# First product of the first layer for 1,536 of 2,304 tokens by Strassen's seven products, with two element-wise jobs moved to GpSimd

## The chip, the cores and the metric

One core of a Trainium2 chip runs the whole program. The time is the device time of one execution in microseconds (us), taken as the median of several runs. Besides it there is one profiled execution of each kernel, in which the start and the length of every instruction are recorded.

## The reference, cut to what matters

```python
# retention attention: q, k, v are (4, 8, 576, 64)
scores = scale * np.matmul(q, k.transpose(0, 1, 3, 2))
attn = np.matmul(scores * Dmat, v)                     # -> x (2304, 512)
h = x @ w_in                                           # first layer: 512 -> 2048
g = np.where(h >= 1, h, np.where(h <= -1, 0.0, (h + 1) ** 2 / 4))
x = g @ w_out                                          # 2048 -> 512
a = x @ w_a                                            # second layer: 512 -> 1536
b = x @ w_b
out = a * b @ w_out2                                   # 1536 -> 512
```

All data are float32. Each matrix operand of the two layers is split into a rounded "high" part and a "low" remainder, and each product is three matmuls: high by high, high by low, low by high.

## The kernel before, in words

Each engine has its own written-out instruction list; semaphores tie the lists together. There are three stages.

**Attention** (16 units of two heads). TensorE, VectorE and ScalarE work on a unit; GpSimd multiplies keys and queries by decays (L389, L396, L400) and does nothing after this stage. The SP queue loads the units and then the first-layer weights.

**First layer**, dense. The tokens are cut in tiles of 512, 512, 256, 512 and 512 columns (`WIDTHS`). For each tile and each of the 16 blocks of 128 hidden features, `hidden(t, f)` makes h with 12 matmuls (L477 to L479) and `project(t, f)` adds the block's share of the output with 12 more (L494 to L496), two blocks behind. All weights of this layer lie in SBUF. The gate of a block is two ReLUs on ScalarE (L893, L895), a sum and a product on VectorE (L717, L720), the rounding on ScalarE (L904) and the low part on VectorE (L726). Beside the dense tiles, in steps listed in `prep_steps`, the seven weight operands for the second layer are prepared: `block_sums` (four sums, VectorE), `round_ops` (ScalarE), `split_ops` (VectorE), and the SP queue stores the result in DRAM (`w2_ops`).

**Second layer**, with Strassen's scheme in Winograd's form. Tokens are taken 768 at a time (`SUPER`, two halves of 384) and there are 12 steps for each 768 tokens, 36 in all (`STEPS2`). In step u TensorE runs seven products P1 to P7, each of six 384-column matmuls (L523, L525, L527). Their order is P1(u), P2(u), P7(u-1), then the shares of the output product (`rows`, L546 to L548), then P5(u), P4(u-1), P6(u), P3(u). P1, P6 and P5 are copied out by ScalarE and added back by VectorE (u1, u2, p5; a0, a1, b1). `rows` runs 5 steps behind (`LAG`), so steps 0 to 4 have no shares; later steps have three, 18 matmuls of 512 columns. VectorE multiplies a by b (`prod1` L763, `prod0` L781, the latter after P4), ScalarE rounds the products (`ph`, L946 and L957) and VectorE makes the low parts (`pl`, L784 and L798). The seven weight operands of a step are one load of 1,792 KB into one of three buffers (`wop`, `load_ops`, L327). At each change of the 768 tokens seven input operands are made from x (`round_op` on ScalarE L857, `split_op` L667 and `difference` L681 on VectorE).

The hand-written order inside a step is what the change rewrites. These lines of the second layer's ScalarE list after its P5 copy are an example of the order that counts:

```python
act.wait_ge(prod0_ready, u)
nc.scalar.activation(ph[g][:, 0:HALF], prod0[:, :], ACT.Copy).then_inc(ph0_ready, 1)
for v in outs_split(u):
    round_out(v)
```

## Time and profile before

| | us |
|---|---|
| median of 3 runs (881.54 to 882.55) | 881.57 |
| the profiled execution | 882.61 |
| its span, first to last instruction | 880.1 |
| TensorE busy in the span | 870.2 |
| VectorE, ScalarE, GpSimd busy | 479.8, 334.6, 37.0 |

The span is 2.5 us shorter than the profiled execution's own time, which holds start and end of the program too. TensorE's matmuls overlap in the records (each is longer than the distance to the next), so its speed is read from the distance between starts, and not from the mean length of one.

### The profile page before, as it was taken

How to read it: one execution, taken by the hardware profiler on the slowest of the kernel's cores; microseconds unless marked ns; L12 is line 12 of the kernel's file. 1: busy time of each engine (PE TensorE's matmuls, PEld its weight loads, DVE VectorE, ACT ScalarE, POOL GpSimd, SP SyncE). 2: the span in 40 equal slices, each digit the busy share in tenths (PEclk: the TensorE clock that was granted, in tenths of full speed). 3: DMA queues.
4: the chain of work that ended last, by engine and by line, in shares of the span. 5: the costliest groups of instructions: out<-in, count | busy, mean ns of one | idle time of the engine just before them, and what ended most of it. 6: DMA issues, size and time to landing. Idle time of an engine off the chain costs nothing.

```text
span 880.1 us, 13001 instructions
## 1 busy us (share of the span) xinstructions
PE 870.2 (99%) x5232; PEld 777.0 (88%) x5232; DVE 479.8 (55%) x829; ACT 334.6 (38%) x598; POOL 37.0 (4%) x54
## 2 busy tenths in 40 slices
PE   7999999999999999999999999999999999999998
PEld 6998888888899888888889999999999999999996
DVE  4686665555656755665653533574433574534443
ACT  1235554444445544444443333342233242223220
POOL 4660000000000000000000000000000000000000
PEclk9999999999999999999999999999999999999999
DMA  9996000223232123222335644545454845454622
GB/s 344 329 348 264 1 0 1 79 111 116 111 123 108 54 107 119 111 112 105 118 149 189 243 168 184 198 157 200 150 198 157 284 159 215 168 216 168 227 60 72
DMA packets 33451, 136.89 MB, mean 156 GB/s; under 512 B 2672, under 2 KB 13424, under 8 KB 28784
## 3 DMA queue, kind: packets, MB, share of 16 engines
q1 hardware_dynamic: 33248, 135.87, 42.0%
q8 instruction: 41, 0.67, 0.3%
q10 hardware_dynamic: 144, 0.20, 0.1%
q14 instruction: 18, 0.15, 0.0%
HBM read 109.32 MB, written 26.74 MB: 155 GB/s over the span
## 4 chain that ended last, share of the span: by engine, by line
PE 97%; DMA 1%; SPq 1%; DVE 0%; ACT 0%; issue 0%; POOL 0%; POOLq 0%; DVEq 0%; ACTq 0%
PE score_b L523 6%; PE score_b L527 6%; PE score_b L525 6%; PE score_a L527 4%; PE score_a L523 4%; PE score_a L525 4%; PE score_a L477 4%; PE kv_b L494 4%; PE kv_b L496 4%; PE score_a L479 4%; PE ret_b L496 4%; PE score_b L479 4%; PE score_a L478 4%; PE kv_b L495 4%; PE score_b L477 4%; PE ret_b L495 4%
## 5 line engine op out<-in xcount | busy, mean ns | idle before, releaser
L717 DVE TENSOR_TENSOR gate_w<-relu_s,relu_r 128x512 f32<-128x512 f32 (+1 forms) x80 | 51.0, 638 | 97.2 <-ACT relu_r L895 97.1
L523 PE MATMUL score_b<-xop_hi,wop 128*128 128x384 f32 x288 | 96.8, 336 | 0.1
L527 PE MATMUL score_b<-xop_hi,wop 128*128 128x384 f32 x288 | 96.7, 336 | 0.0
L525 PE MATMUL score_b<-xop_lo,wop 128*128 128x384 f32 x288 | 96.5, 335 | 0.0
L904 ACT ACTIVATE gh<-gated 128x512 fp32r<-128x512 f32 (+1 forms) x80 | 47.2, 590 | 105.9 <-DVE gated L720 105.9
L726 DVE TENSOR_TENSOR gl<-gated,gh 128x512 fp32r<-128x512 f32 (+1 forms) x80 | 51.1, 639 | 50.8 <-ACT gh L904 50.6
L523 PE MATMUL score_a<-xop_hi,wop 128*128 128x384 f32 x216 | 72.2, 334 | 0.0
L527 PE MATMUL score_a<-xop_hi,wop 128*128 128x384 f32 x216 | 72.2, 334 | 0.0
L525 PE MATMUL score_a<-xop_lo,wop 128*128 128x384 f32 x216 | 72.2, 334 | 0.0
L954 ACT ACTIVATE p<-score_b 128x384 f32<-128x384 f32 x36 | 17.7, 490 | 105.3 <-PE score_b L527 105.3
L523 PEld LDWEIGHTS score_b<-xop_hi,wop 128*128 128x128 f32 x288 | 54.1, 188 | 2.0 <-ACT p L954 0.4
L946 ACT ACTIVATE ph<-prod 128x384 fp32r<-128x384 f32 x36 | 18.9, 526 | 96.4 <-DVE prod L763 96.4
L525 PEld LDWEIGHTS score_b<-xop_lo,wop 128*128 128x128 f32 x288 | 54.1, 188 | 1.3
L527 PEld LDWEIGHTS score_b<-xop_hi,wop 128*128 128x128 f32 x288 | 54.0, 188 | 0.0
L720 DVE SCALAR_TENSOR_TENSOR gated<-relu_s,gate_w 128x512 f32<-128x512 f32 (+1 forms) x80 | 51.1, 638 | 2.7
L781 DVE TENSOR_TENSOR prod<-score_a,a 128x384 f32<-128x384 f32 x18 | 10.0, 557 | 72.6 <-PE score_a L527 72.6
L893 ACT ACTIVATE relu_s<-score_a,half 128x512 f32<-128x512 f32 (+1 forms) x40 | 25.8, 646 | 55.4 <-PE score_a L479 55.4
L781 DVE TENSOR_TENSOR prod<-score_b,a 128x384 f32<-128x384 f32 x18 | 10.0, 557 | 64.5 <-PE score_b L527 64.5
L477 PE MATMUL score_a<-xh,w1a 128*128 128x512 f32 (+1 forms) x120 | 44.4, 370 | 0.0
L478 PE MATMUL score_a<-xl,w1a 128*128 128x512 f32 (+1 forms) x120 | 44.2, 368 | 0.0
L479 PE MATMUL score_a<-xh,w1a 128*128 128x512 f32 (+1 forms) x120 | 44.1, 368 | 0.0
L548 PE MATMUL kv_b<-wo_hi,pl 128*128 128x512 f32 x112 | 43.9, 392 | 0.0
(129 smaller groups left out, 2144.1 us busy)
## 6 DMA issues: line engine op xcount, KB each, us to landing
wop<-w_ops SPq DMA_DIRECT2D x36, 1792.0 KB, 7.2
w_ops<-op_hi SPq DMA_DIRECT2D x12, 896.0 KB, 4.7
w_ops<-op_lo SPq DMA_DIRECT2D x12, 896.0 KB, 6.5
kq<-k_q SPq DMA_DIRECT2D x16, 576.0 KB, 6.2
wo_raw<-w_out SPq DMA_DIRECT2D x9, 1024.0 KB, 9.6
kvt<-kv_tok SPq DMA_DIRECT2D x16, 512.0 KB, 5.7
ab_raw<-w_ab SPq DMA_DIRECT2D x12, 512.0 KB, 3.7
w1a_raw<-w SPq DMA_DIRECT2D x10, 512.0 KB, 10.1
```

Source lines behind the costliest of these rows:

```text
L477: pe.matmul(o, w1_slab(f, 0)[:, at], xh[:, k, 0:WIDTHS[t]], start=(k == 0), stop=False)
L478: pe.matmul(o, w1_slab(f, 0)[:, at], xl[:, k, 0:WIDTHS[t]], start=False, stop=False)
L479: mm = pe.matmul(o, w1_slab(f, 1)[:, at], xh[:, k, 0:WIDTHS[t]], start=False, stop=(k == KT - 1))
L495: pe.matmul(o, w1_slab(f, 0)[:, at], gl[:, f % RING, 0:WIDTHS[t]], start=False, stop=False)
L496: mm = pe.matmul(o, w1_slab(f, 1)[:, at], gh[:, f % RING, 0:WIDTHS[t]], start=False, stop=(f == NF1 - 1))
L523: pe.matmul(o, w[:, 0, at], xop_hi[b][:, k, :], start=(start and k == 0), stop=False, skip_group_check=True)
L525: pe.matmul(o, w[:, 0, at], xop_lo[b][:, k, :], start=False, stop=False, skip_group_check=True)
L527: mm = pe.matmul(o, w[:, 1, at], xop_hi[b][:, k, :], start=False, stop=(k == 1), skip_group_check=True)
L717: nc.vector.tensor_tensor(gate_w[:, 0:WIDTHS[t]], relu_s[:, 0:WIDTHS[t]], relu_r[:, 0:WIDTHS[t]], ALU.add).then_inc(gatew_ready, 1)
L720: nc.vector.scalar_tensor_tensor(out=gated[:, 0:WIDTHS[t]], in0=relu_s[:, 0:WIDTHS[t]], scalar=1.0, in1=gate_w[:, 0:WIDTHS[t]], op0=ALU.mi ...
L726: nc.vector.tensor_tensor(gl[:, f % RING, 0:WIDTHS[t]], gated[:, 0:WIDTHS[t]], raw(gh[:, f % RING, 0:WIDTHS[t]]), ALU.subtract).then_inc(g ...
L904: nc.scalar.activation(gh[:, f % RING, 0:WIDTHS[t]], gated[:, 0:WIDTHS[t]], ACT.Copy).then_inc(gh_ready, 1)
```

## The change

**First layer.** The token tiles of the dense form become two of 384 (`WIDTHS`), which cover 768 tokens. The other 1,536 tokens get their first product by seven products in 16 new steps (`V1`), 8 for each 768 tokens, with two feature blocks in a step. The steps of both layers are now one numbering, v = 0 to 51 (`V`): v 0 to 15 are the first layer's, v 16 to 51 the second layer's (u = v - 16). The output product of these tokens stays dense: `chunk` (12 matmuls of 384 columns), four in each of the steps 3 to 18, two after P7 and two after P4. The gate now works on quarters of 384 columns: one ReLU (ScalarE, `gate_relu`), two operations on VectorE (`gate_sum`), the rounding (ScalarE, `gate_high`), and the low part on **GpSimd** (`low_parts`).

**Weights.** The first layer's weight operands are stored in DRAM during the dense tiles (`store_slabs`, `store_s`), with the four sums on **GpSimd** and the rounding and splitting at new `prep_steps`, and are loaded again step by step. The second layer's preparation leaves the dense tiles: operands u+1 are made in SBUF during step u for the first 768 tokens (`second_sums` on **GpSimd**, `round_ops`, `split_ops` in two parts), used from there, and stored for the later loads.

The diff, cut to its core:

```diff
-TC = 512
-WIDTHS = (TC, TC, TC // 2, TC, TC)
+TC = 384
+WIDTHS = (TC, TC)
+V1 = (NS - 1) * NF1 // 2
+V = V1 + NS * NF2
+TILES = tuple(range(1, NS)) + tuple(range(NS))
+FIRST = tuple(j * NF1 // 2 for j in range(NS - 1)) + tuple(V1 + j * NF2 for j in range(NS))
-W1A = 10
+W1A = 12
-        prep_steps = {(1, 1): 0, (1, 5): 1, (1, 9): 2, (1, 13): 3, (2, 2): 4, (2, 8): 5,
-                      (3, 1): 6, (3, 5): 7, (3, 9): 8, (3, 13): 9, (4, 1): 10, (4, 5): 11}
+        prep_steps = {(0, 10): 0, (0, 12): 1, (0, 14): 2, (1, 0): 3, (1, 2): 4, (1, 4): 5, (1, 6): 6,
+                      (1, 8): 7}
...
         SP queue
+            for p in range(NF1 // 2):
+                load_s(p)
+                store_slabs(p)
+                if p:
+                    store_s(p - 1)
...
         GpSimd
+            def second_sums(u):
+                v = V1 + u
+                pool.wait_ge(ab_loaded, 16 * (u + 1))
+                pool.wait_ge(p4_done, v - WBUF + 1)
...
+                sums(a11, a12, a21, a22, *[o[:, (3 + i) * AW:(4 + i) * AW] for i in range(4)], sums_ready, u)
+            def low_parts(p, i):
...
+                pool.wait_ge(gh1_ready, 4 * p + i + 1)
+                nc.gpsimd.tensor_tensor(pl[at][:, half], g[:, :], raw(ph[at][:, half]),
+                                        ALU.subtract).then_inc(gl1_ready, 1)
+            for v in range(1, V1 + NF2):
+                if v <= V1:
+                    low_parts(v - 1, 0)
+                    low_parts(v - 1, 1)
+                if 0 <= v + 1 - V1 < NF2:
+                    second_sums(v + 1 - V1)
+                if v <= V1:
+                    low_parts(v - 1, 2)
+                    low_parts(v - 1, 3)
...
         TensorE, in step(v) before P1
+                    if v < 2:
+                        pe.wait_ge(relu_ready, 2 * (NF1 * NT - 3 + 2 * v))
+                    elif u < 2:
+                        pe.wait_ge(g_ready, 4 * (v - 2) + 4)
+                    else:
+                        pe.wait_ge(prod0_ready, u - 1)
+                    if 0 <= u < NF2:
+                        pe.wait_ge(op_lo_ready, 2 * u + 2)
+                    else:
+                        pe.wait_ge(wop_loaded[v % WBUF], 16 * loads_of(v))
...
         VectorE
+            def gate_sum(p, i):
+                s = [prod1, prod0, prod0, prod1][i]
+                h = [a0[p % 2][:, :], a1[:, :], b1[:, :], main_b[p % 2]][i]
+                o = [a0[p % 2], a1, b1, prod1][i]
+                dve.wait_ge(s_ready, 4 * p + i + 1)
+                nc.vector.scalar_tensor_tensor(out=s[:, :], in0=s[:, :], scalar=1.0, in1=s[:, :], op0=ALU.min,
+                                               op1=ALU.mult).then_inc(v_ready, 1)
+                dve.wait_ge(v_ready, 4 * p + i + 1)
+                nc.vector.tensor_tensor(o[:, :], h, s[:, :], ALU.max).then_inc(g_ready, 1)
...
         VectorE, in step(v) after prod0 and the first low part
+                if 0 <= u + 1 < NF2:
+                    split_ops(u + 1, 1)
+                add_chunks(v, 1)
...
         ScalarE, in step(v)
+                if gated_before:
+                    gate_relu(v - 1, 0)
+                    gate_relu(v - 1, 1)
...
+                    nc.scalar.activation(u_sum[:, :], main_b[v % 2], ACT.Copy).then_inc(u1_copied, 1)
+                if gated_before:
+                    gate_high(v - 1, 0)
+                    gate_high(v - 1, 1)
+                if 0 <= u + 1 < NF2:
+                    round_ops(u + 1, 0)
+                if gated_before:
+                    gate_relu(v - 1, 2)
+                    gate_high(v - 1, 2)
...
+                    nc.scalar.activation(p5[:, :], p5_b, ACT.Copy).then_inc(p5_copied, 1)
+                if gated_before:
+                    gate_relu(v - 1, 3)
+                    gate_high(v - 1, 3)
+                elif v:
+                    act.wait_ge(prod0_ready, u)
+                    nc.scalar.activation(ph[g][:, 0:HALF], prod0[:, :], ACT.Copy).then_inc(ph0_ready, 1)
+                if 0 <= u + 1 < NF2:
+                    round_ops(u + 1, 1)
...
+                    nc.scalar.activation(u_sum[:, :], main_b[v % 2], ACT.Copy).then_inc(u2_copied, 1)
```

`split_ops` is unchanged in size: part 0 is 768 columns (the operands of P1, P2 and P4), part 1 is 1,024 (those of P5, P6, P7 and P3), and `op_lo_ready` rises by one after each.

## Rows read from the trace of the kernel before

**Rows 1.** Page, part 1 (busy us, share, instructions) and part 2 (40 slices).

```profile
PE 870.2 (99%) x5232; PEld 777.0 (88%) x5232; DVE 479.8 (55%) x829; ACT 334.6 (38%) x598; POOL 37.0 (4%) x54
...
DMA  9996000223232123222335644545454845454622
```

**Rows 2.** Waits of TensorE (us in total, times, longest), both queues.

```profile
PE score_b L415 <- DMA kq<-k_q: 5.6, 1, 5.6
...
PEld score_b L523 <- ACT p L954: 0.4, 1, 0.4
```

**Rows 3.** Windows by stage: us, busy and count by engine, granted clock, DMA share, GB/s.

```profile
72.36:461.60 389.24, 389.20 (x1898) 329.94 (x1898) 234.72 (x360) 188.81 (x307) 0.00 (x0) 1.00 0.25 96
461.60:477.00 15.40, 15.30 (x84) 14.47 (x83) 4.91 (x9) 4.64 (x10) 0.00 (x0) 1.00 0.47 154
...
19.00:72.36 53.36, 53.09 (x975) 48.63 (x972) 38.33 (x99) 17.15 (x36) 29.71 (x39) 1.00 0.94 339
```

**Rows 4.** Timeline, two hidden blocks a dense step apart, and the stage's end.

```profile
151.31 0.39 PE L477 MATMUL score_a<-xh,w1a 128*128 128x512 f32 x1
...
156.75 0.39 PE L477 MATMUL score_a<-xh,w1a 128*128 128x512 f32 x1
...
461.59 0.33 PE L523 MATMUL score_a<-xop_hi,wop 128*128 128x384 f32 x1
```

**Rows 5.** Timeline, P5 to P3 of one second-layer step.

```profile
597.77 0.33 PE L523 MATMUL score_b<-xop_hi,wop 128*128 128x384 f32 x1
...
598.83 0.33 PE L523 MATMUL score_a<-xop_hi,wop 128*128 128x384 f32 x1
...
599.87 0.33 PE L523 MATMUL score_b<-xop_hi,wop 128*128 128x384 f32 x1
...
600.07 0.56 DVE L781 TENSOR_TENSOR prod<-score_a,a 128x384 f32<-128x384 f32 x1 [4.92 <-PE score_a L527]
...
600.66 0.53 ACT L957 ACTIVATE ph<-prod 128x384 fp32r<-128x384 f32 x1 [1.08 <-DVE prod L781]
```

**Rows 6.** Timeline, one operation ready behind another.

```profile
589.24 0.53 ACT L957 ACTIVATE ph<-prod 128x384 fp32r<-128x384 f32 x1 [1.08 <-DVE prod L781]
...
589.67 0.61 ACT L862 ACTIVATE wo_hi<-wo_raw 128x512 fp32r<-128x512 f32 x1
```

**Rows 7.** Lines by form, VectorE: busy us, mean ns, idle before.

```profile
L763 DVE TENSOR_TENSOR prod<-a,b 128x384 f32<-128x384 f32 x36 | 20.1, 558 | 3.8
...
L667 DVE TENSOR_TENSOR xop_lo<-x_all,xop_hi 128x768 fp32r<-128x768 f32 x21 | 19.9, 954 | 0.8 <-ACT xop_hi L857 0.6
...
L660 DVE TENSOR_TENSOR op_lo<-op_sum,op_hi 128x1024 fp32r<-128x1024 f32 x12 | 14.7, 1226 | 0.0
...
L657 DVE TENSOR_TENSOR op_lo<-ab_raw,op_hi 128x768 fp32r<-128x768 f32 x12 | 11.5, 958 | 1.0 <-ACT op_hi L840 0.6
...
L759 DVE TENSOR_TENSOR b<-score_b,p 128x384 f32<-128x384 f32 x18 | 10.0, 557 | 6.0 <-PE score_b L527 5.8
```

**Rows 8.** Lines by form, ScalarE.

```profile
L957 ACT ACTIVATE ph<-prod 128x384 fp32r<-128x384 f32 x36 | 19.0, 526 | 39.0 <-DVE prod L781 39.0
...
L954 ACT ACTIVATE p<-score_b 128x384 f32<-128x384 f32 x36 | 17.7, 490 | 105.3 <-PE score_b L527 105.3
...
L842 ACT ACTIVATE op_hi<-op_sum 128x1024 fp32r<-128x1024 f32 x12 | 12.5, 1043 | 0.0
```

**Rows 9.** Timeline, GpSimd and VectorE late in attention.

```profile
48.62 0.87 POOL L396 TENSOR_TENSOR qd<-kq,decays 128x384 f32<-128x384 f32 x1 [1.60 <-PE ret_b L459]
...
63.51 1.70 POOL L396 TENSOR_TENSOR qd<-kq,decays 128x384 f32<-128x384 f32 x1 [1.12 <-PE ret_b L459]
...
63.26 1.23 DVE L638 TENSOR_TENSOR w1a<-w1a_raw,w1a 128x1024 fp32r<-128x1024 f32 x1 [0.27 <-ACT w1a L834]
```

**Rows 10.** Page, part 6: issues, KB each, us to landing.

```profile
wop<-w_ops SPq DMA_DIRECT2D x36, 1792.0 KB, 7.2
...
ab_raw<-w_ab SPq DMA_DIRECT2D x12, 512.0 KB, 3.7
```

More of the change, by code:

```diff
@@ L116, in build @@
             w1b = blocks("w1b", NF1 - W1A, W1, first)
-            ab_raw = sb("ab_raw", [P, 4 * AW], F32, first)
-            op_hi = sb("op_hi", [P, WOP], F32R, first)
+            s_raw = [sb(f"s_raw{i}", [P, 2, DM], F32, first) for i in range(2)]
             with ExitStack() as s:
-                op_sum = sb("op_sum", [P, WOP], F32, s)
-            op_lo = sb("op_lo", [P, WOP], F32R, first)
+                s_sum = low_halves("s_sum", 2, 4 * AW, s)
+            s_op = blocks("s_op", 2, 4 * AW, first)
         with ExitStack() as second:
+            prod0 = sb("prod0", [P, HALF], F32, second)
+            prod1 = sb("prod1", [P, HALF], F32, second)
+            a1 = sb("a1", [P, HALF], F32, second)
+            b1 = sb("b1", [P, HALF], F32, second)
             wo_hi = [sb(f"wo_hi{i}", [P, GROUP, DM], F32R, second) for i in range(2)]
@@ L136, in build @@
                 xop_lo.append(sb(f"xop_lo{i}", [P, 2, HALF], F32R, second))
-            wop = [sb(f"wop{i}", [P, 2, WOP], F32R, second) for i in range(WBUF)]
+            with ExitStack() as s:
+                wop_sum = low_halves("wop_sum", WBUF, WOP, s)
+            wop = blocks("wop", WBUF, WOP, second)
             ph, pl = [], []
@@ L529, in product, with chunk @@
                 return mm
+            def chunk(n):
+                q, half, m = n // 8, n // 4 % 2, n % 4
+                pe.wait_ge(gl1_ready, 8 * q + 8)
+                pe.wait_ge(wo_loaded[q % 2], 32 * (q // 2 + 1))
+                if n < 4:
+                    pe.wait_ge(y_copied, KT * NT)
+                else:
+                    pe.wait_ge(rows_out[n % 4], n // 4)
+                o, at, tokens = y_b[n % 4][:, 0:HALF], slice(m * P, (m + 1) * P), slice(half * HALF, (half + 1) * HALF)
+                for i in range(GROUP):
+                    hi, lo = ph[(GROUP * q + i) % GBUF][:, tokens], pl[(GROUP * q + i) % GBUF][:, tokens]
+                    w_hi, w_lo = wo_hi[q % 2][:, i, at], wo_lo[q % 2][:, i, at]
+                    pe.matmul(o, w_hi, hi, start=(i == 0), stop=False)
+                    pe.matmul(o, w_hi, lo, start=False, stop=False)
+                    mm = pe.matmul(o, w_lo, hi, start=False, stop=(i == GROUP - 1))
+                mm.then_inc(rows_done, 1)
             def rows(n, half):
@@ L571, in step2 @@
-                for n, half in mine:
-                    rows(n, half)
-                if u < STEPS2:
-                    if u == 0:
+                    pe.wait_ge(u2_copied, v)
+                    product(7, v - 1, main_b[(v - 1) % 2], False).then_inc(p7_done, 1)
+                for n in chunks(v, 0):
+                    chunk(n)
+                if u >= 0:
+                    for n, half in slots(u):
+                        rows(n, half)
+                if v < V:
+                    if v == 0:
@@ L590, in _ @@
+            for v in range(V + 1):
+                step(v)
             for n, half in slots(STEPS2 + 1):
@@ L681, in difference, with move @@
                 nc.vector.tensor_tensor(o, x, y, ALU.subtract).then_inc(t_ready, 1)
+            def move(v, place):
+                for j, kind, i in moves(v, place):
+                    if kind == "op":
+                        split_op(j, i)
+                    else:
+                        difference(j, i)
             def split_out(u):
@@ L799, in step2 @@
                                             ALU.subtract).then_inc(pl_ready, 1)
[L800 to L806 removed]
+                move(v, 2)
+            for v in range(V + 1):
+                step(v)
             add_rows(STEPS2, 2)
@@ new lines, in _, with gate_relu @@
+                    if (t, f) in prep_steps:
+                        round_s(prep_steps[t, f])
+                    if t == NT - 1 and 9 <= f < 9 + OPS:
+                        round_op(0, f - 9)
+            def gate_relu(p, i):
+                s = [prod1, prod0, prod0, prod1][i]
+                h = [a0[p % 2][:, :], a1[:, :], b1[:, :], main_b[p % 2]][i]
+                act.wait_ge([a0_ready, a1_ready, b1_ready, p4_done][i], p + 1)
+                if p and i < 2:
+                    act.wait_ge(gl1_ready, 4 * p)
+                elif i >= 2:
+                    act.wait_ge(g_ready, 4 * p + 2)
+                    if i == 3:
+                        act.wait_ge(gl1_ready, 4 * p)
+                nc.scalar.activation(s[:, :], h, ACT.Relu, bias=half[:, 0:1], scale=0.5).then_inc(s_ready, 1)
@@ L973, in _ @@
+                move(v, 2)
+            for v in range(V + 1):
+                step(v)
             copy_rows(STEPS2, 2)
```

543 lines of the change are left out of this document (327 added, 216 removed).

## Prediction, on record before the change was run

> **What bounds the kernel now.** I read the page first. TensorE is busy 870.2 of 880.1 us, every other engine has half its time free, and the DMA slices are nearly idle in the stretch where the first layer runs [rows 1]. The waits say where TensorE's missing 10 us are: 5.6 us for the first keys, and inside the two layers one wait of 0.4 us, behind ScalarE's P5 copy in the second layer's second step [rows 2]. The windows confirm it: 389.20 of 389.24 us busy in the dense stage, granted clock 1.00 [rows 3]. So the kernel takes as long as TensorE's list does, fewer columns are worth their full time, and any wait the new order brings is paid in full.
>
> **Matmul prices.** A dense step of 24 matmuls of 512 columns takes 156.75 - 151.31 = 5.44 us, 0.2267 us each [rows 4]. P4 of six 384-column matmuls takes 599.87 - 598.83 = 1.04 us, 0.1733 us each [rows 5]. The difference is 128 columns in 0.0533 us, 2.4 columns per ns, so each matmul costs its columns and 13.3 ns more. That makes 0.120 us at 256 columns. The dense window agrees: it holds all but two blocks of 12, 1,512 x 0.2267 + 384 x 0.120 = 388.9 against 389.2 us [rows 3].
>
> **The columns removed.** Before: 1,536 x 0.2267 + 384 x 0.120 = 394.3 us. After: dense part 2 x 16 x 24 = 768 matmuls, 16 steps x 42 = 672, 64 chunks x 12 = 768, together 2,208 x 0.1733 = 382.7 us. Seven products instead of eight save 96 matmuls of 384 (16.6 us); the narrower tiles give 5.0 us back in per-matmul cost. Net **-11.6 us**, and -0.3 for the measured excess of 0.3 us over the formula. The 0.4 us wait also goes: its step now has chunks and a gate around it, or is another step. **-12.3 us** in all.
>
> **Dense tiles.** A dense step shrinks from 5.44 to 24 x 0.1733 = 4.16 us. ScalarE per block: two ReLUs, a rounding, two VectorE operations to wait for; some 2.7 us at 384 columns, and 1.0 more where a weight block is rounded [rows 8]: 3.7 of 4.16. VectorE: 3 x 0.56 + 1.23 = 2.9 [rows 7]. A block's low part is needed four half-steps (8.3 us) after its h, and the chain takes 3.3. The new prep steps add 1.04 and 1.23 us in every second step and eat one to two of the 5 us spare. The split of tile 1's x is the closest: ready some 0.4 us before its matmuls. I cost all this at nothing; without that cover it would be some 0.5 us per late step.
>
> **The queues.** Out of the dense stage go 12 loads of 512 KB and 24 stores of 896 KB. In come 8 loads of 512, 16 + 16 slab stores of 512, 512 and 256, and 8 stores of 1,024 KB. From f = 10 on each prep step releases 1,024 + 512 + 1,792 KB = 3.4 MB on SP every 8.3 us; the attention stage moved 339 GB/s at 0.94 DMA share [rows 3], so one such batch takes 10.0 us. After five batches the queue is 8 us late; `round_s` of the last pair is due 16.6 us after its release. Just covered; a miss stops ScalarE and then the gate. In the steps, 36 loads of 1,792 KB become 40 (7.2 us each [rows 10], in steps of 7.3 to 15.6) and 16 output slabs of 1,024 KB join: 1.8 + 2.1 MB against 15.6 us. No wait. Twelve ab loads of 3.7 us [rows 10] and the 12 stores now lie in steps 15 to 28; in steps 19 and 20, the shortest, ab still lands about 1 us before ScalarE asks.
>
> **The gate in the first-layer steps.** With chunks a step is 7 x 1.04 + 4 x 2.08 = 15.6 us. VectorE has eight gate operations, three sums and up to four adds (15 x 0.56 = 8.4), ScalarE eleven to thirteen of 0.5 to 0.58. From step 3 on it hides. Steps 1 and 2 have no chunks: 7.28 us of TensorE over a chain that ScalarE's order makes serial. I followed it with 0.56 and 0.53 us per operation, 0.2 us from a product's end to VectorE [rows 5], 0.05 to 0.1 us between engines, and 0.43 to 0.48 us pitch where an operation is ready behind another [rows 6]. From P1(1)'s start in step 1: a1 ready 0.8, gate 0 and 1 on VectorE to 2.9, a0 and b1 to 3.85, ReLU 2 to 4.4, gate 2 to 5.6, rounding 2, then two copies of y on ScalarE, and only then the P5 copy, done at 7.5. P3 could have started at 6.24: 1.3 us wait. ReLU 3 and gate 3 follow, P1(2) needs them: 0.6 more. Step 2 starts behind GpSimd's low part and the u2 copy: P4 waits 1.1 for b1, P3 0.65, P1(3) 0.6. Sum **+4.5 us** (ends 2 and 7: each term half or half again). After that TensorE's 4.16 us of chunks catches everything up.
>
> **The new hand-over.** P1(v) of the steps with u = 0 to 11 waits for `op_lo_ready` 2u + 2, both halves of its operands, though P1 reads only the first half. The second half is rounded on ScalarE behind `ph0`, which waits for `prod0`, which waits for P4 of the step before. Counted from P4's end: prod0 starts at 0.20 and ends 0.76 [rows 5], ph0 starts at 0.80, `round_ops` part 1 starts 0.43 later [rows 6] and takes 1.04 [rows 8] to 2.27, `split_ops` part 1 runs 2.32 to 3.55 [rows 7], TensorE starts at 3.6. Behind P4 it has only P6 and P3, 2.08 us. It waits **1.5 us**, and 0.1 for the first weights. In v = 15 to 18 two chunks (4.16 us) lie between P4 and P6 and cover it. In v = 19 to 26 nothing does (the rows come before P5): eight waits, 8 x 1.6 = **+12.8 us**. Ends: 8 x 1.2 if engines hand over at once, 8 x 2.2 if a low part or a row add slips in. Behind P1 wait P2, P7 and the rows; nothing else becomes late.
>
> **Steps 15 and 16.** They hold the operands of the next 768 tokens (five operations of 0.95 on VectorE in 15), four gates, four adds and a split of 0.96 and 1.23: 15.35 us of VectorE in 15.6. Operands 0 are ready about 0.2 us before P1(16). Nothing, if GpSimd leaves VectorE alone.
>
> **GpSimd.** No row shows a low part there. The nearest is a product of 384 columns in 0.87 us [rows 9]; I take 0.9 for a low part and 0.6 for a sum, four of each at most per step: 6 us, hidden. But late in attention the same product took 1.70 us: it started at 63.51, inside VectorE's w1 split of 63.26 to 64.49, which reads two SBUF operands, and it ended 0.72 after it [rows 9]. The two cannot run at once. That it also works the other way, VectorE held by GpSimd, no row shows. If it does: up to three holds of 0.9 in steps 1 and 2, up to 4.3 in step 15 (two low parts, four sums) less 0.2 spare, up to 3.4 in step 16: 10.2 us at most, nothing at least. One row speaks for a lock, so I take a quarter, **+2.5 us**.
> The Trainium skill, "SBUF — State Buffer", section "Who interferes with whom", says that a VectorE instruction with two SBUF inputs and a GpSimd instruction that reads SBUF exclude each other for a whole instruction, whichever is first; the trace's 1.70 for 0.87 agrees in the one direction. By that rule alone, every collision paid, the sum would be that of rival 1, 897 us, and not 889.
>
> **The sum.** -12.3 + 4.5 + 12.8 + 2.5 = +7.5 us. On the profiled execution: 882.6 (span 880.1 and 2.5 around it) + 7.5 = 890.1. The median of the runs is 1.0 lower, so **889.1 us**.
>
> **Rivals.**
> 1. GpSimd's lock in full: every collision above is paid, -12.3 + 4.5 + 12.8 + 10.2 = +15.2, **897 us**. For it: the 1.70 row. Against it: the holds need GpSimd first, and most VectorE gate work lies between them.
> 2. The stores fall behind in the dense stage: `round_s` of pairs 6 and 7 waits, or the operands of step 0 wait for the slabs. Five us late less what the gate spares, on top of the forecast: **893 us**. For it: 3.4 MB per 8.3 us against 339 GB/s. Against it: the first two pairs leave early.
> 3. The hand-over costs nothing: the second halves are ready before P3 ends, in all eight steps. It decides where the chain from P4 to the split stays under 2.08 us. Then -12.3 + 4.5 + 1 = -6.8, **875 us**, faster. For it: nothing but my reading of one list's order; if VectorE and ScalarE reached those operations earlier than P4 lets them, I have misread it.
> 4. Something between: hand-over waits of half a us, no lock: -12.3 + 4.5 + 4 to 8, **878 to 882 us**.
>
> **How the numbers follow.** Differences under 0.2% (1.8 us) cannot be told from no change. Forecast 0.60, rival 1 0.14, rival 2 0.11, rival 3 0.07, rival 4 0.08 (0.05 of it within 0.2%). Faster 0.10, same 0.05, slower 0.85. Range: terms at their low ends (2, 9.6, 0) give 881 and at their high ends (7, 17.6, 10.2) 904; both at once is unlikely. I take 884 to 897, which leaves out rivals 3 and 4 and the extremes.
>
> **What would show it.** In the profile after: a 384-column matmul every 0.173 us everywhere in the first layer; TensorE waits of about 1.6 us, eight of them, on VectorE's `op_lo` split, one before each P1 of v = 20 to 27 and none before 16 to 19; waits on the P5 copy and on gates in steps 1 and 2 only; GpSimd near 0.9 us per low part, and gaps before VectorE's gate operations if the lock works both ways. The prediction is wrong if the `op_lo` waits are absent, if TensorE waits in steps 3 to 14, or if the dense tiles show waits of more than 2 us.

## The result and the profile after

The changed kernel takes **898.0 us** (897.44 to 899.2, four runs) against 881.59 for the kernel before on the same chip: ratio 1.0185, 95% interval 1.0168 to 1.0203. The forecast was 889.1, its range 884 to 897. The direction was right and the time lies 1.0 us above the range. The span of the profiled execution is 897.4 us, 17.3 more than before, where the forecast had +7.5.

The page of the kernel after, part 1 (beside [rows 1]):

```profile
PE 864.2 (96%) x5520; PEld 825.6 (92%) x5520; DVE 516.6 (58%) x873; ACT 349.0 (39%) x650; POOL 186.7 (21%) x198
```

TensorE's busy time fell by 6.0 us and the span rose by 17.3, so the loss lies in waits. Its waits (beside [rows 2]; us in total, times, longest):

```profile
PE score_b L684 <- DVE wop L843: 7.3, 5, 1.7
PE score_a L684 <- DVE wop L843: 6.0, 4, 1.7
PE score_b L576 <- DMA kq<-k_q: 5.2, 1, 5.2
PE score_a L638 <- DVE xl L820: 2.8, 1, 2.8
PE score_a L684 <- issue: 2.7, 1, 2.7
PE score_b L684 <- ACT p L1230: 1.6, 2, 1.2
PE score_b L684 <- DVE b L971: 1.1, 1, 1.1
```

L684 is a product's first matmul, `wop L843` the low part of the four sums (`split_ops` part 1), `xl L820` the low part of a dense tile's x. The longest, 5.2 us, is the first load, as before. By stage (beside [rows 3]; dense tiles, steps 1 and 2, steps 3 to 15, steps 16 to 26, the rest):

```profile
72.35:206.80 134.45, 131.53 (x749) 130.06 (x746) 99.30 (x133) 75.65 (x129) 34.52 (x32) 0.99 0.72 261
206.80:233.40 26.60, 23.15 (x128) 21.53 (x127) 13.91 (x26) 12.26 (x26) 7.55 (x7) 1.00 0.65 251
233.38:439.19 205.81, 203.08 (x1170) 202.78 (x1171) 115.74 (x198) 92.29 (x175) 60.81 (x57) 1.00 0.47 171
439.19:584.78 145.59, 132.24 (x714) 125.17 (x715) 90.41 (x134) 58.73 (x103) 47.45 (x48) 1.00 0.53 202
584.78:893.20 308.42, 308.39 (x1601) 285.97 (x1602) 150.31 (x262) 90.49 (x179) 0.00 (x0) 1.00 0.51 181
```

Read the first two numbers of each row against each other: after GpSimd's last operation (fifth row) TensorE loses nothing, in the first, second and fourth rows it loses 2.9, 3.5 and 13.4 us. (A matmul's record is 0.33 us long and the next starts after 0.17, so each wait shows 0.16 shorter here than by the starts, which I use below.) The third row loses 2.7, all of it just before its end; its 1,170 matmuls at 0.1733 us are 202.8 us, and with that wait 205.7 of the 205.8.

**The eight hand-overs.** One of them, from the timeline of the kernel after (prod0 waited for P4; then its rounding, `round_ops`, `split_ops`, and P1):

```profile
492.83 0.56 DVE L994 TENSOR_TENSOR prod<-score_a,a 128x384 f32<-128x384 f32 x1
...
493.42 0.53 ACT L1236 ACTIVATE ph<-prod 128x384 fp32r<-128x384 f32 x1 [0.40 <-DVE prod L994]
...
493.85 1.04 ACT L1065 ACTIVATE wop<-wop_sum 128x1024 fp32r<-128x1024 f32 x1
...
494.54 0.34 PE L688 MATMUL score_b<-xop_hi,wop 128*128 128x384 f32 x1
...
494.93 1.23 DVE L843 TENSOR_TENSOR wop<-wop_sum,wop 128x1024 fp32r<-128x1024 f32 x1 [1.08 <-ACT wop L1065]
...
496.30 0.41 PE L684 MATMUL score_a<-xop_hi,wop 128*128 128x384 f32 x1 [1.43 <-DVE wop L843]
```

TensorE's last matmul before it starts at 494.54 and would be followed at 494.71; P1 starts at 496.30, 1.59 late. There are eight of these, five of 1.59 and three of 1.88 or 1.89, 13.6 us in all, at 496.30 to 584.78, one before each P1 of v = 20 to 27.

**Step 15 into 16.** VectorE and GpSimd in step 15, from the timelines of the two engines:

```profile
425.56 1.12 DVE L946 SCALAR_TENSOR_TENSOR prod<-prod 128x384 f32<-128x384 f32 x1 [0.93 <-ACT prod L1176]
426.72 0.98 DVE L949 TENSOR_TENSOR b<-b,prod 128x384 f32<-128x384 f32 x1
427.62 1.49 DVE L839 TENSOR_TENSOR wop<-ab_raw,wop 128x768 fp32r<-128x768 f32 x1
429.09 3.13 DVE L850 TENSOR_TENSOR xop_lo<-x_all,xop_hi 128x768 fp32r<-128x768 f32 x2
...
437.87 1.23 DVE L843 TENSOR_TENSOR wop<-wop_sum,wop 128x1024 fp32r<-128x1024 f32 x1 [1.60 <-ACT wop L1065]
```

```profile
427.25 1.05 POOL L522 TENSOR_TENSOR wop_sum<-wop_sum,ab_raw 128x256 f32<-128x256 f32 x1
428.37 1.34 POOL L524 TENSOR_TENSOR wop_sum<-ab_raw,wop_sum 128x256 f32<-128x256 f32 x1
429.68 1.73 POOL L551 TENSOR_TENSOR pl<-b,ph 128x384 fp32r<-128x384 f32 x1
436.96 0.99 POOL L551 TENSOR_TENSOR pl<-prod,ph 128x384 fp32r<-128x384 f32 x1 [5.56 <-ACT ph L1185]
```

Each stretched operation takes its own length and what the other engine still had to do on its own. GpSimd's low part takes 0.99 alone (436.96) and 1.73 beside the 768-column split. Its last sum starts at 428.37 behind VectorE's L839, which ends at 429.11, and ends 0.60 us after that. L839 itself was issued at 427.62 under GpSimd's sum of 427.25 and takes 1.49, where its like before takes 0.958 [rows 7]. So VectorE is held by GpSimd as well as the other way round. Step 15's chain comes late at P1(16) by 2.9 us (the wait of 2.7 above, which the profile puts to "issue"; L843's split ends at 439.10 and P1 starts at 439.19), and P1(17) by 1.2.

**Dense tiles.** The same at the change from tile 0 to tile 1. VectorE and GpSimd, then TensorE, then TensorE's windows:

```profile
125.33 1.77 DVE L831 TENSOR_TENSOR s_op<-s_sum,s_op 128x1024 fp32r<-128x1024 f32 x1
127.02 1.09 DVE L914 TENSOR_TENSOR gate_w<-relu_s,relu_r 128x384 f32<-128x384 f32 x1
...
133.34 1.23 DVE L831 TENSOR_TENSOR s_op<-s_sum,s_op 128x1024 fp32r<-128x1024 f32 x1 [0.39 <-ACT s_op L1051]
134.49 4.09 DVE L820 TENSOR_TENSOR xl<-x_all,xh 128x384 fp32r<-128x384 f32 x4
```

```profile
124.50 1.51 POOL L519 TENSOR_TENSOR s_sum<-s_raw 128x256 f32<-128x256 f32 x1 [30.22 <-DMA s_raw<-w]
...
133.89 1.26 POOL L519 TENSOR_TENSOR s_sum<-s_raw 128x256 f32<-128x256 f32 x1 [4.17 <-DMA s_raw<-w]
135.12 1.04 POOL L520 TENSOR_TENSOR s_sum<-s_raw 128x256 f32<-128x256 f32 x1
```

```profile
135.71 0.41 PE L638 MATMUL score_a<-xh,w1a 128*128 128x384 f32 x1 [2.77 <-DVE xl L820]
```

```profile
130.00:135.00 5.00, 2.95 (x17) 2.63 (x16) 3.60 (x6) 3.78 (x9) 1.11 (x1) 1.00 1.02 331
135.00:140.00 5.00, 4.14 (x13) 3.17 (x14) 4.60 (x6) 1.22 (x3) 3.08 (x4) 0.70 1.06 412
```

The four splits of tile 1's x take 4.09 us, about 1.02 each, and alternate with GpSimd's sums of 1.04. The first matmul is 2.9 us late. The next 15 matmuls, up to 140.59, take 4.88 us instead of 2.60: 2.3 us more, of which some 0.7 is waiting for the later splits and 1.6 the clock (both estimates, from the same starts). For the granted clock falls: 0.70 in the window 135 to 140, matmuls 0.32 us apart instead of 0.173 up to 140.4. That is the lower level, 1.2 GHz. With 0.2 later in the tile the dense stage loses 5.4 us.

The hold on the first split explains only 0.5 of the 2.9 us, for TensorE's first matmul needs that split alone. VectorE came to it late: GpSimd's sums of the pair before, from 124.50 on, had already stretched its operations there to 1.77 and 1.09 us, where 1.23 and 0.56 are their lengths alone. These sums start when their load has landed (30.2 and 4.2 us of waiting for `s_raw` above), and in the SP queue that load stands behind the store of an earlier pair. What the lateness is made of, e3 shows below.

### The profile page after: what moved, and what is told of

Same layout as the page of the kernel before. It is cut to its first block, busy times and chain, and to the rows that moved or that the text cites. A ratio compares the mean times of both kernels' runs of the same rounds, so it can differ in the third digit from the quotient of the medians.

```text
span 897.4 us, 14103 instructions
## 1 busy us (share of the span) xinstructions
PE 864.2 (96%) x5520; PEld 825.6 (92%) x5520; DVE 516.6 (58%) x873; ACT 349.0 (39%) x650; POOL 186.7 (21%) x198
## 4 chain that ended last, share of the span: by engine, by line
PE 80%; DVE 11%; ACT 4%; issue 2%; DMA 1%; SPq 1%; POOL 0%; ACTq 0%; DVEq 0%; POOLq 0%
PE score_b L684 7%; PE score_b L688 7%; PE score_b L686 7%; PE score_a L684 5%; PE score_a L688 5%; PE score_a L686 5%; PE kv_b L724 3%; PE kv_b L725 3%; PE kv_b L723 3%; PE ret_b L724 3%; PE ret_b L725 3%; PE ret_b L723 3%; PE ret_b L707 2%; PE ret_b L705 2%; PE kv_b L707 2%; PE kv_b L705 2%
## 5 line engine op out<-in xcount | busy, mean ns | idle before, releaser
L684 PE MATMUL score_b<-xop_hi,wop 128*128 128x384 f32 x416 | 140.3, 337 | 10.5 <-DVE wop L843 7.3
L688 PE MATMUL score_b<-xop_hi,wop 128*128 128x384 f32 x416 | 139.5, 335 | 0.0
L686 PE MATMUL score_b<-xop_lo,wop 128*128 128x384 f32 x416 | 139.3, 335 | 0.0
L684 PE MATMUL score_a<-xop_hi,wop 128*128 128x384 f32 x312 | 104.7, 336 | 9.1 <-DVE wop L843 6.0
L688 PE MATMUL score_a<-xop_hi,wop 128*128 128x384 f32 x312 | 104.2, 334 | 0.0
L684 PEld LDWEIGHTS score_b<-xop_hi,wop 128*128 128x128 f32 x416 | 78.1, 188 | 14.8 <-issue 8.8
L688 PEld LDWEIGHTS score_b<-xop_hi,wop 128*128 128x128 f32 x416 | 78.1, 188 | 0.0
L684 PEld LDWEIGHTS score_a<-xop_hi,wop 128*128 128x128 f32 x312 | 58.6, 188 | 10.8 <-issue 10.2
L946 DVE SCALAR_TENSOR_TENSOR prod<-prod 128x384 f32<-128x384 f32 x64 | 37.7, 589 | 40.2 <-ACT prod L1176 40.2
L551 POOL TENSOR_TENSOR pl<-a,ph 128x384 fp32r<-128x384 f32 x32 | 35.5, 1128 | 112.9 <-ACT ph L1185 112.9
L686 PEld LDWEIGHTS score_a<-xop_lo,wop 128*128 128x128 f32 x312 | 58.6, 188 | 0.0
L688 PEld LDWEIGHTS score_a<-xop_hi,wop 128*128 128x128 f32 x312 | 58.6, 188 | 0.0
L850 DVE TENSOR_TENSOR xop_lo<-x_all,xop_hi 128x768 fp32r<-128x768 f32 x35 | 35.8, 1042 | 14.3 <-ACT xop_hi L1091 14.3
L724 PE MATMUL kv_b<-wo_lo,ph 128*128 128x512 f32 x112 | 43.9, 392 | 0.0
```

The source lines that it names most:

```text
L551: nc.gpsimd.tensor_tensor(pl[at][:, half], g[:, :], raw(ph[at][:, half]), ALU.subtract).then_inc(gl1_ready, 1)
L684: pe.matmul(o, w[:, 0, at], xop_hi[b][:, k, :], start=(start and k == 0), stop=False, skip_group_check=True)
L686: pe.matmul(o, w[:, 0, at], xop_lo[b][:, k, :], start=False, stop=False, skip_group_check=True)
L688: mm = pe.matmul(o, w[:, 1, at], xop_hi[b][:, k, :], start=False, stop=(k == 1), skip_group_check=True)
L724: pe.matmul(o, hi, w_lo, start=False, stop=False)
L850: nc.vector.tensor_tensor(xop_lo[b][:, :, :], x_source(j, i), raw(xop_hi[b][:, :, :]), ALU.subtract).then_inc(xop_ready, 1)
```

## The experiments

The kernel before ran on the same chip beside each of them, and the ratios are to it. "Waits" below are what a matmul's start is late against 0.174 us behind the one before.

### One part undone at a time

**e1_first_half** lets P1 go when the first half of its operands is ready, and asks for the second half before P5, which reads it:

```diff
                     if 0 <= u < NF2:
-                        pe.wait_ge(op_lo_ready, 2 * u + 2)
+                        pe.wait_ge(op_lo_ready, 2 * u + 1)
...
+                    if 0 <= u < NF2:
+                        pe.wait_ge(op_lo_ready, 2 * u + 2)
                     product(5, v, p5_b, True)
```

> The changed kernel with one wait moved: P1 of the steps u = 0 to 11 waits for the first half of its operands only, and the wait for the second half goes ahead of P5. Theory (the eight hand-over waits of 1.6 to 1.9 us, 13.6 us in the trace, come from this wait alone): they vanish, P5 finds its half long ready, and the kernel falls by 12.5 to 14 us, to about 884.5 us. Rival (VectorE's and ScalarE's lists are late as a whole, the wait only shows it): the idle time reappears before P7, P5 or P4 of the same steps, and the kernel falls by less than 5 us. The waits of steps 1, 2, 15 and 16 should stay, though that before P1 of step 16 may shrink.

Measured: 881.93 us (881.26 to 882.59, ten runs), ratio 1.0001 (0.9992 to 1.001). All eight waits are gone, and the two before P1(16) and P1(17) too. Nothing takes their place but 0.3 to 0.7 us at 444.58, 452.43, 569.43 and 579.59. The kernel falls by 16.1 us, more than the 12.5 to 14 expected: I had thought that the waits of steps 15 and 16 would stay, but they too were waits for the second half. The whole loss of the change against no change lay in this one constant; what is left is a draw. Its waits of TensorE:

```profile
PE score_a L638 <- DVE xl L822: 3.1, 2, 2.9
PE score_b L684 <- ACT p L1232: 1.6, 2, 1.2
```

**e2_fill_second** leaves GpSimd's four sums of the second layer's preparation out. Four memsets of the same width stand in their place, which read nothing; the last four operands of a step are then zero.

```diff
-                sums(a11, a12, a21, a22, *[o[:, (3 + i) * AW:(4 + i) * AW] for i in range(4)], sums_ready, u)
+                for i in range(4):
+                    nc.gpsimd.memset(o[:, (3 + i) * AW:(4 + i) * AW], 0.0).then_inc(sums_ready, 1)
```

> The changed kernel with the second layer's four weight sums per step left out: GpSimd writes zeros of the same width instead, so it reads nothing from SBUF there (the last four operands are zero, the rest of the work and its order stay). Theory (VectorE is held by GpSimd's sums in steps 15 and 16): VectorE's operations at that place return from 0.95 to 1.5 us to their lone lengths (0.56 at 384 columns, 0.95 at 768), and the waits before P1 of steps 16 and 17 (2.9 and 1.2 us) fall to under 1 us together; kernel 3 to 4 us faster. Rival (VectorE simply has 15.35 us of work in a 15.6 us step): the waits stay within 0.5 us. The eight hand-over waits stay at 13 to 14 us.

Measured: 893.92 us (893.66 to 894.34), ratio 1.0136 (1.0121 to 1.0152), 4.1 us less than the kernel after. VectorE in the same place of step 15, where the 768-column pair now takes 2.04 and not 3.13:

```profile
424.94 0.56 DVE L947 SCALAR_TENSOR_TENSOR prod<-prod 128x384 f32<-128x384 f32 x1 [0.94 <-ACT prod L1177]
...
426.01 0.95 DVE L840 TENSOR_TENSOR wop<-ab_raw,wop 128x768 fp32r<-128x768 f32 x1
427.48 2.04 DVE L851 TENSOR_TENSOR xop_lo<-x_all,xop_hi 128x768 fp32r<-128x768 f32 x2 [0.52 <-ACT xop_hi L1092]
```

The wait before P1(16) is 0.8 instead of 2.9 and that before P1(17) is gone (3.3 us less), and all eight hand-overs are 1.59, 12.7 us together (0.9 us less). So the hand-over costs 12.7 by its own order, as forecast, and GpSimd's sums cost the other 4.1. The two causes overlap in e1, which removes both.

**e3_fill_first** does the same to the first layer's sums (left out in the same way):

```diff
-                sums(a[:, 0, 0:AW], a[:, 0, AW:], a[:, 1, 0:AW], a[:, 1, AW:],
-                     *[o[:, i * AW:(i + 1) * AW] for i in range(4)], s_sums_ready, p)
+                for i in range(4):
+                    nc.gpsimd.memset(o[:, i * AW:(i + 1) * AW], 0.0).then_inc(s_sums_ready, 1)
```

> The changed kernel with the first layer's four weight sums per pair left out in the same way: GpSimd writes zeros of the same width during the dense tiles. Theory A (GpSimd's sums hold VectorE's gate and split of tile 1's x): the 2.9 us wait before the first matmul of tile 1 falls under 1 us, the stretch of half clock behind it does not occur, and the kernel is 4 to 5 us faster. Theory B (ScalarE's list is late: rounding of a pair right ahead of the x split): the wait falls to 1.5 to 2.5 us only, since ScalarE's own operations keep their lengths. Theory C (the stores are late): the wait stays as it is.

Measured: 893.03 us (892.36 to 895.74), ratio 1.0133 (1.0119 to 1.0147), 5.0 us less. The dense wait is gone entirely and with it the half clock behind it, 5.4 us. VectorE's split of tile 1's x:

```profile
130.12 1.96 DVE L820 TENSOR_TENSOR xl<-x_all,xh 128x384 fp32r<-128x384 f32 x4
```

The dense tiles of this execution start 1.5 us earlier than those of the kernel after (attention, which the edit leaves alone, was that much shorter), so its 130.12 stands for 131.7 there, against 134.49: VectorE was 2.8 us late. It was already 1.5 us late at its split of the first pair (116.54 there, 113.49 here), from GpSimd's sums at 82.7 to 94.3; the sums at 124.50 added the other 1.3. Between them it caught up by only 0.33 us per block, for ScalarE and VectorE wait for each other in turn, and late blocks follow each other 3.83 us apart (VectorE's weight splits in the kernel after at 103.90, 107.73 and 111.56) where TensorE needs 4.16.

But the wait before P1(16), the same 2.7 us as in the kernel after, is now followed by half clock. Its window, where the granted clock stands third from the end, and the matmuls 0.32 us apart:

```profile
430.00:435.00 5.00, 2.73 (x9) 2.76 (x10) 4.05 (x6) 4.25 (x7) 1.00 (x1) 0.65 0.44 178
```

```profile
432.27 0.66 PE L684 MATMUL score_a<-xop_hi,wop 128*128 128x384 f32 x1 [2.74 <-issue]
432.73 0.52 PE L686 MATMUL score_a<-xop_lo,wop 128*128 128x384 f32 x1
433.05 0.52 PE L688 MATMUL score_a<-xop_hi,wop 128*128 128x384 f32 x1
```

Here half clock lasts twice as long, to 438.4, and costs 2.9 us by the starts of the matmuls. So 5.4 us left the dense stage and 2.9 came back here in the profiled execution; the wait before P1(17), 1.2 us, was gone with it.

**e4_tiles384** changes only the tiles of the kernel before, to measure the price of narrower matmuls:

```diff
-WIDTHS = (TC, TC, TC // 2, TC, TC)
+WIDTHS = (384,) * 6
```

> The kernel before with one edit: six token tiles of 384 columns in the dense first layer instead of 512, 512, 256, 512, 512; same columns, 2,304 matmuls instead of 1,920. Theory (each matmul costs its columns and 13.3 ns): 2,304 x 0.1733 = 399.3 against 394.3 us, 5.0 us slower, 0 to 1 us more for one more tile boundary. Rival (cost goes by columns alone): no difference. If the boundary by itself is what costs (VectorE's split of the next tile's x), waits of TensorE appear before the first matmuls of the tiles.

Measured: 886.61 us (886.47 to 887.38), +4.9, ratio 1.0057 (1.0044 to 1.0069). The price per matmul is right to within the two waits of 0.3 us before a tile's first matmul (198.16 and 331.70), which the 4.9 holds too.

### What would make the change pay

All of these contain e1's edit. **e5_prep_early** prepares the weights at blocks 7, 9 and 11 of tile 0 and away from the change of tile:

```diff
-        prep_steps = {(0, 10): 0, (0, 12): 1, (0, 14): 2, (1, 0): 3, (1, 2): 4, (1, 4): 5, (1, 6): 6,
-                      (1, 8): 7}
+        prep_steps = {(0, 7): 0, (0, 9): 1, (0, 11): 2, (1, 1): 3, (1, 3): 4, (1, 5): 5, (1, 7): 6,
+                      (1, 9): 7}
```

> The kernel with the moved wait (881.9 us) and one more edit: the rounding and splitting of the first layer's pair operands at blocks 7, 9 and 11 of tile 0 and 1, 3, 5, 7, 9 of tile 1, so that none stands at block 14, right ahead of the split of tile 1's x, and GpSimd's sums are done before it. Theory: the 3.1 us wait before tile 1's first matmul goes, and with it the stretch of half clock behind it (some 2 us): 5 to 5.5 us faster, about 876.5 us. Rival (stores late): the time comes back as a wait for operands before step 0, or on ScalarE's first input operand in tile 1; then under 2 us are won.

Measured: 881.42 us (880.99 to 883.21, eleven runs), ratio 0.9996 (0.9987 to 1.0005). The gain did not come: 5 to 5.5 us were expected, 0.5 was measured, within the noise. The wait was divided, not removed, and there is no half clock. The later pairs' sums, whose loads stand in the queue behind the earlier pairs' stores, moved too (to 111.51, 120.84 and 131.11) and now run beside other blocks of tile 0:

```profile
PE kv_b L655 <- DVE gl L925: 2.3, 2, 1.7
...
PE score_a L638 <- DVE xl L822: 1.6, 1, 1.6
```

**e6_p5_early** moves the P5 copy of steps 1 and 2 ahead of the third gate quarter on ScalarE:

```diff
+                if 1 <= v <= 2:
+                    act.wait_ge(b1_ready, v)
+                    act.wait_ge(p5_done, v + 1)
+                    nc.scalar.activation(p5[:, :], p5_b, ACT.Copy).then_inc(p5_copied, 1)
                 if gated_before:
                     gate_relu(v - 1, 2)
                     gate_high(v - 1, 2)
```

> The kernel with the moved wait and another edit: in steps 1 and 2 alone ScalarE copies P5 out before the third gate quarter and the copies of y, not behind them. Theory (the serial order of ScalarE's list makes the waits of these steps): the two waits before P3 (1.3 and 0.6 us) go, those before P1 of steps 2 and 3 stay within 0.3 of their 0.5 us, that on b1 (1.3 us) stays; 1.5 to 2 us faster, about 880 us. Rival (VectorE's gate operations are the limit): the waits move to the next P1, and under 0.7 us is won.

Measured: 883.02 us (881.95 to 884.79), ratio 1.0013 (1.0004 to 1.0022), 1.1 slower than e1. The rival was right: the gate's chain is the limit, and the copy only decides where TensorE stands. In step 1 two waits became one of 2.35 us, followed by half clock; in step 2 three became one of 2.0, which was not. Together they come to 4.4 us against 4.3 in e1, so the loss is the clock. TensorE and a window of e6:

```profile
222.03 0.44 PE L684 MATMUL score_a<-xop_hi,wop 128*128 128x384 f32 x1 [2.18 <-DVE prod L951]
```

```profile
220.00:225.00 5.00, 2.97 (x10) 2.98 (x11) 2.28 (x5) 2.98 (x7) 1.64 (x2) 0.74 1.02 434
```

**e7_low_vector** gives the gate's low parts back to VectorE, each behind the gate operation that frees it:

```diff
             GpSimd
-                if v <= V1:
-                    low_parts(v - 1, 0)
-                    low_parts(v - 1, 1)
...
             VectorE
                     if gated_before:
+                        low_parts(v - 1, 0)
+                        low_parts(v - 1, 1)
                         gate_sum(v - 1, 2)
```

> The kernel with the moved wait and the gate's low parts of the first-layer steps on VectorE again, not on GpSimd; the weight sums stay on GpSimd. Theory (GpSimd's help costs VectorE nearly what it saves, and both matter only where there is no slack): steps 3 to 14 show no waits either way; VectorE's longest operations there go back to 0.56; in steps 1 and 2 two low parts of 0.56 now stand in the serial chain and in step 15 VectorE has 2.2 us more work: 2 to 5 us slower than 881.9. Rival (the offload is a loss, held operations cost more): 1 us or more faster.

Measured: 880.26 us (879.45 to 882.71, eleven runs), ratio 0.9983 (0.9975 to 0.9992), 1.7 faster than e1. I had expected slower; the rival was right. The waits at 444 and 452 are gone and that at 228.06 falls from 1.3 to 0.8: VectorE has more to do and is done sooner: its busy time rises by 20.6 us (519.4 to 540.0), though 64 low parts of 0.55 are 35, so some 15 us of its busy time had been holds (an estimate).

**e8_both** joins e5 and e6.

> The three edits together: the moved wait, the earlier preparation, the earlier P5 copy. If they are independent: 881.9 - 5.3 - 1.8 = 874.8 us, 0.8% faster than the kernel before, close to what the saved columns alone are worth (12.3 us less 3 us of waits left = 872 to 873). If the waits feed on one another, it stays above 877.

Measured: 882.62 us (881.49 to 885.53), ratio 1.0007 (0.9997 to 1.0018). Missed by 8 us: it has the merged wait of e6 with its half clock, and half clock behind a 1.9 us wait at 128.72 as well.

**e9_first_vector** is e7 with the first layer's four sums on VectorE too, the rounding and the split one block behind them:

```diff
             GpSimd
-            for p in range(NF1 // 2):
-                pool.wait_ge(s_loaded[p % 2], 16 * (p // 2 + 1))
...
             VectorE, after a block's gate
                     if (t, f) in prep_steps:
-                        split_s(prep_steps[t, f])
+                        first_sums(prep_steps[t, f])
+                    if (t, f - 1) in prep_steps:
+                        split_s(prep_steps[t, f - 1])
```

> The kernel with the moved wait and the low parts on VectorE (880.3 us) and now the first layer's weight sums on VectorE too, at blocks 8, 10, 12 of tile 0 and 0, 2, 4, 6, 8 of tile 1, with rounding and splitting one block later, as the kernel before did it. Theory (the dense tiles wait because GpSimd's sums hold VectorE's gate and x split; four sums cost VectorE 4 x 0.42 us by itself, but 5 us when shared): the 2.7 and 0.8 us waits at tile 1 and the stretch of half clock go, 4.5 to 5.5 us faster, about 875.3 us. Rival (VectorE is full in the dense tiles: 2.9 us per block plus 2.9 in every second, of 4.16): waits on the gate's low part appear at blocks 10 to 15, and under 2 us is won.

Measured: 878.83 us (877.36 to 879.17), ratio 0.9957 (0.9944 to 0.9971). The first version that is faster than the kernel before by more than 0.2%, but 1.4 us faster than e7 and not 4.5 to 5.5: of the two the rival is nearer. The wait for tile 1's x is 2.2 instead of 2.7 to 3.1, though no other engine holds VectorE there, half clock still follows it, and 0.3 us of waiting for a gate's low part stands late in tile 0 (129.66).

**e10_all_vector** moves the second layer's sums as well, so that GpSimd rests after attention:

```diff
             VectorE
                 if 0 <= u + 1 < NF2:
+                    second_sums(u + 1)
                     split_ops(u + 1, 0)
```

> As the run before, and the second layer's weight sums on VectorE as well: GpSimd does nothing after attention. Theory (GpSimd's help is worth nothing where VectorE has room): steps 19 to 26 unchanged, in steps 15 and 16 VectorE has 1.7 us more of its own work and no longer 3 to 5 us of holds: within 1 us of the run before. Rival (in step 15 VectorE is full, 17.6 us of work in 15.6, and the sums are what GpSimd is good for): waits of 1 to 3 us before P1 or P5 of steps 16 and 17.

Measured: 882.24 us (880.72 to 882.59, eleven runs), ratio 0.9996 (0.9987 to 1.0004): 3.4 slower than e9. A new wait of 0.9 us stands at 451.27, on VectorE's low part of a product, and six of 0.2 to 0.5 at 487 to 498, 2.5 us with the first. There VectorE's list has no room, and these sums are the job that GpSimd is good for. Two lines by form, a sum on VectorE in e10 and the same on GpSimd in e9 (a mean of 0.82, with holds; 0.73 alone):

```profile
L799 DVE TENSOR_TENSOR wop_sum<-ab_raw 128x256 f32<-128x256 f32 x12 | 5.0, 418 | 0.0
```

```profile
L520 POOL TENSOR_TENSOR wop_sum<-ab_raw 128x256 f32<-128x256 f32 x12 | 9.8, 817 | 0.0
```

**e11_late_y** is e9 with the two copies of the last dense output moved from the middle of step 1 to the end of step 2, on both engines:

```diff
-                if v == 1:
-                    copy_y(NT - 1)
...
+                if v == 2:
+                    copy_y(NT - 1)
                 move(v, 2)
```

> As the run with both offloads of the first layer undone, and the copies of the last dense y moved from the middle of step 1 to the end of step 2, on both engines. Theory (ScalarE's list makes the wait before P3 of step 1): that wait of 1.4 us falls to 0.5, no other grows, 0.8 to 1 us faster. Rival (the gate chain on VectorE is as long): the wait moves to P1 of step 2, nothing won; if it grows past 2 us, a stretch of half clock follows, as in the run with the earlier P5 copy.

Measured: 878.22 us (876.39 to 879.36), ratio 0.9952 (0.9939 to 0.9964). The wait on the P5 copy in step 1 falls from 1.38 to 0.63, the other four are unchanged. Its 0.6 us against e9 is less than the two kernels' runs can tell apart; the wait shows it, the time does not.

**e12_best** is e11 with the first three pairs' sums at blocks 5, 7 and 9.

```diff
-        prep_steps = {(0, 8): 0, (0, 10): 1, (0, 12): 2, (1, 0): 3, (1, 2): 4, (1, 4): 5, (1, 6): 6,
+        prep_steps = {(0, 5): 0, (0, 7): 1, (0, 9): 2, (1, 0): 3, (1, 2): 4, (1, 4): 5, (1, 6): 6,
```

> The kernel of e11_late_y with the first-layer sums of pairs 0 to 2 started three blocks of tile 0 earlier (after blocks 5, 7 and 9 instead of 8, 10 and 12). Theory, VectorE is full at the end of tile 0: an attention block has 4.16 us of TensorE and 2.9 us of VectorE's own work, and the sums of a pair add about 2.9 us in every second block, so in the last blocks VectorE falls behind and its split of tile 1's x comes late. With three more blocks between the last sums and the split the lag is made up: the dense wait of 2.2 us falls under 0.5, no half clock follows it, and the time is about 878.2 - 3.5 = 874.7 us. Rival, the split is late by its own place, right behind the last block's other work, whatever the sums do: the wait stays at 1.5 us or more and under 1 us is won.

Measured: 877.01 us (876.16 to 878.24), ratio 0.9947 (0.9933 to 0.996), the lowest of all, though its interval and e11's overlap. Neither theory holds whole. The wait at the split is 0.4 us and no half clock follows, but 1.0 and 0.7 us now stand in blocks of tile 0. The three add up to 2.1, against 2.2 and 0.3 in e11. VectorE and TensorE of e12 at the first:

```profile
112.85 1.23 DVE L813 TENSOR_TENSOR w1b<-w1b_raw,w1b 128x1024 fp32r<-128x1024 f32 x1 [0.39 <-ACT w1b L1066]
113.99 0.42 DVE L817 TENSOR_TENSOR s_sum<-s_raw 128x256 f32<-128x256 f32 x1
...
117.20 0.56 DVE L927 TENSOR_TENSOR gl<-gated,gh 128x384 fp32r<-128x384 f32 x1 [0.59 <-ACT gh L1169]
```

```profile
117.81 0.44 PE L641 MATMUL kv_b<-gh,w1a 128*128 128x384 f32 x1 [0.84 <-DVE gl L927]
```

The sum shown is the first of four. They and a weight split stand ahead of a gate whose low part TensorE is due to read. In tile 0 a pair's 1.7 us of sums and 1.2 of split come on top of 2.9 us in every second block, 8.7 us for two blocks of 4.16 (an estimate from the lengths alone): they do not fit at either of the two places tried.

## Why the prediction was wrong in size

- **Columns** (-12.3): held. Matmuls of 384 columns start 0.1733 us apart wherever nothing waits, and e4 gave +4.9 for the narrower tiles against 5.0 by the same two prices. In e1 this gain is all spent: 4.3 us in steps 1 and 2, 5.5 at tile 1 (3.1 before its first matmul, 2.4 behind it, most of that half clock), 2.0 in the four small waits.
- **The hand-over** (+12.8): held in place, cause and size. Eight waits of 1.59 in e2, 12.7 us; in the kernel after 13.6, since three are 0.3 longer with GpSimd's sums beside them. e1 removes them.
- **Steps 1 and 2** (+4.5): 1.31, 0.50, 1.28, 0.63 and 0.55, together 4.3, each at the forecast's place. I read P4's 1.1 as waiting for b1 and it was. The lever I drew from the P5 wait was wrong (e6); the copies of y ahead of it were worth 0.75 (e11).
- **"Nothing becomes late in steps 3 to 14"**: held, no wait.
- **"Dense tiles ... I cost all this at nothing"**: this is the step that failed. Measured 5.4 us, of which 2.9 before tile 1's first matmul and 2.3 behind it with the half clock; waits of more than 2 us there were a sign that the prediction named for being wrong. I had the split of tile 1's x as the closest case, 0.4 us to spare (0.6 in e3, so that was right), and then priced GpSimd's holds only in the steps; the first layer's four sums run in exactly these blocks. e3 shows that the sums cause it, and that what VectorE loses to them early is won back at only 0.33 us per block. I had compared VectorE's 2.9 us and ScalarE's 3.7 with 4.16 one by one; as the two wait for each other, a late block takes 3.83. e9, e11 and e12 show that it is not the hold alone: on VectorE the same sums still leave 2.1 to 2.5 us of waits, in one place or divided. So the cover that I counted was too thin for any extra VectorE time, and the hold made it worse.
- **GpSimd** (+2.5, ends 0 and 10.2): mis-sized. The lock works both ways (e2), and in steps 15 and 16 it costs 3.3 us and 0.8 in the hand-overs, 4.1 by the medians. "A quarter" of the collisions was too few (its 4.3 for step 15 should also be 4.2 by its own prices, which changes nothing): VectorE's late list and GpSimd's list start on the same event, so they alternate for several operations in a row. Steps 1 and 2 had little of it: with the low parts back on VectorE (e7) they lose 0.4 us less.
- **Rival 1** named 897, almost the time measured, but that is luck, for it got there by other terms: it wanted 10.2 us in the steps, where there were 4.1. The rest came from the dense stage, which it did not hold. The Trainium skill's page "SBUF — State Buffer", section "Who interferes with whom", has the two engines exclude each other for a whole instruction, whoever is first; the rows agree in both directions (1.49 for 0.96 and 1.73 for 0.99 above).
- **Rival 2** (stores late) did not happen: the only transfer that TensorE waits for is the first load. But the order of the queue does decide when GpSimd's sums start, and so what they collide with. **Rivals 3 and 4** fell with the eight waits.

Account of the span: -12.3 columns, +4.3, +13.6, +4.1 (2.9 and 1.2), +5.4 make +15.1 of the measured +17.3. Counted from start to start over whole stretches, and not wait by wait, steps 1 and 2 come to 4.9, steps 16 and 17 to 4.3 and the hand-overs to 14.6, since the matmul behind a wait mostly starts 0.1 late as well: then it is +16.9. The last 0.4 us I cannot place.

What stays open: when half clock follows a wait. It followed the 2.9 us before P1(16) in e3 and not the same wait in the kernel after; it followed 2.2 us at the split in e9 and not in e11; it followed 1.9 us in e8 and not in e5. The length of the one wait does not decide it, and no run here was made for this question alone. Windows of e9 and e11 behind the same wait:

```profile
134.00:136.00 2.00, 1.96 (x7) 1.99 (x8) 1.85 (x4) 1.42 (x4) 0.00 (x0) 0.58 0.98 253
```

```profile
134.00:136.00 2.00, 1.56 (x9) 1.59 (x10) 1.85 (x5) 1.83 (x5) 0.00 (x0) 1.00 1.06 340
```

So a small difference between two of these kernels is partly this: of the versions that differ by 1 us I rank none above another.

## What to carry to other kernels

Where a producer makes operands in two halves, let the first consumer wait for the half that it reads: one constant here was worth 16 us, more than the 12.3 that the fewer columns saved. Where two engines hand a chain back and forth, compare the length of the whole chain with the time of a block, not each engine's work by itself: here 3.83 us of 4.16, so a loss of 1 us took three blocks to win back. Work moved to an idle engine is not free if it reads SBUF while VectorE's two-input operations run: price it as the sum of both engines' times in that stretch, above all where both start on the same event, and compare it with leaving it on VectorE, which here was shorter for all but one job. And when a wait is moved rather than removed, look whether waits merge: apart they cost their length, together they can cost the clock as well.
